# Heads' q and k and the output tiles turned in 32-row blocks by VectorE instead of TensorE

### What does this kernel compute?

```python
def _attn_ref(q, k, v, cap):
    scale = 1.0 / np.sqrt(q.shape[-1])
    scores = scale * np.matmul(q, k.transpose(0, 1, 3, 2))
    scores = cap * np.tanh(scores / cap)
    scores = scores - np.max(scores, axis=-1, keepdims=True)
    attn = np.exp(scores)
    attn = attn / (np.sum(attn, axis=-1, keepdims=True) + 1e-09)
    return np.matmul(attn, v).astype(np.float32)

def _moe_ref(x, w_in, w_out):
    h = x @ w_in
    g = np.where(h > 0.0, h, np.exp(np.minimum(h, 0.0)) - 1.0)
    return (g @ w_out).astype(np.float32)
...
    x = attn_out.transpose(0, 2, 1, 3).reshape(B * S, H * D)
    return _moe_ref(x=x, **moe_kwargs)
```

### Which lines change?

For the last two batches a head's q and k are loaded by four transfers instead of two, each into 32 partitions of 14 whole rows (3,584 bytes), q twice and k twice, shifted by 32 columns; one VectorE operation turns all 32 x 32 blocks into the PSUM bank that TensorE wrote before. The keys then stand in another order, which the splits of ScalarE and VectorE undo by their access patterns. Every output tile is turned by one VectorE operation from PSUM straight into `y_rows`, without ScalarE's copy and TensorE's transposes. The output is stored in four transfers per batch by SyncE's queue, in pieces of 32 columns (128 bytes); the last batch is stored tile by tile, each in four transfers, the last two of them by ScalarE's queue. The first two batches' q, k and v are read in another row order.

```diff
+BLK = 32
+BLOCKS = S // BLK
+QUADS = P // BLK
+TURNED = 2 * H
...
 def attention_feed_forward(nc, q, k, v, cap, w_in, w_out, out):
-    q_t = q.rearrange("b h (p c) d -> b h p c d", c=NT)
-    k_t = k.rearrange("b h (p c) d -> b h p c d", c=NT)
-    v_t = v.rearrange("b h (p c) d -> b h p c d", c=NT)
+    q_t = q.rearrange("b h (c p) d -> b h p c d", c=NT)
+    k_t = k.rearrange("b h (c p) d -> b h p c d", c=NT)
+    v_t = v.rearrange("b h (c p) d -> b h p c d", c=NT)
+    q_runs = q.rearrange("b h (i t) d -> b h i (t d)", t=BLOCKS)
+    k_runs = k.rearrange("b h (i t) d -> b h i (t d)", t=BLOCKS)
     w_in_t = w_in.rearrange("(kc p) f -> p kc f", p=P)
     w_out_t = w_out.rearrange("(kf p) c -> p kf c", p=P)
-    out_t = out.rearrange("(b p c) m -> b p c m", b=B, c=NT)
+    out_t = out.rearrange("(b i t) (c r j) -> b r i t c j", b=B, t=BLOCKS, r=QUADS, j=BLK)
...
         e_sb = [sb(f"e_sb{i}", [P, S]) for i in range(2)]
         g_hi = sb("g_hi", [P, KF, S], F32R)
         g_lo = sb("g_lo", [P, KF, S], F32R)
-        y_cols = [sb(f"y_cols{i}", [P, S]) for i in range(2)]
-        y_rows = sb("y_rows", [T, NT, DM])
+        y_rows = sb("y_rows", [P, BLOCKS, CO, BLK])
...
             return slice(0, D) if i == 0 else slice(D, P)
+        def qk_rows(i):
+            return qk_nat[i][0:T, 0:NT * 2 * D].rearrange("p (c a d) -> p c a d", c=NT, a=2)
+        def loads_before(n):
+            late = max(n - TURNED, 0) // 2
+            return 32 * (n // 2 - late) + 16 * QUADS * late
+        def keys_of(n, rows):
+            if n < TURNED:
+                return rows
+            return rows.rearrange("d (t c e) -> d c e t", c=NT, t=BLOCKS)
+        def keys_in_order(n, rows):
+            if n < TURNED:
+                return rows
+            return rows.rearrange("d (c e t) -> d c e t", c=NT, t=BLOCKS)
+        def store_batch(eng, m, r):
+            return eng.dma_start(out_t[m, r].rearrange("i t c j -> i (t c) j"),
+                                 y_rows[r * BLK:(r + 1) * BLK, :, :, :].rearrange("i t c j -> i (t c) j"))
+        def store_tile(eng, m, c, r):
+            return eng.dma_start(out_t[m, r, :, :, c], y_rows[r * BLK:(r + 1) * BLK, :, c, :])
         def w_cols(w):
...
                 b, s, i = n // H, n % H, n % 2
                 wait(sp, qk_transposed, n - 1)
-                for a, src in enumerate((q_t, k_t)):
-                    sp.dma_start(qk_nat[i][:, :, a, :], src[b, s]).then_inc(qk_loaded[i], 16)
+                if n < TURNED:
+                    for a, src in enumerate((q_t, k_t)):
+                        sp.dma_start(qk_rows(i)[:, :, a, :], src[b, s]).then_inc(qk_loaded[i], 16)
+                    return
+                for r in range(QUADS):
+                    src = q_runs if r < 2 else k_runs
+                    at = BLK * (1 - r % 2)
+                    sp.dma_start(qk_nat[i][r * BLK:(r + 1) * BLK, at:at + BLOCKS * D], src[b, s]).then_inc(qk_loaded[i], 16)
             def load_v(n):
...
                         load_qk(n + 3)
                     if n + 1 < TOTAL:
                         load_v(n + 1)
+                    if b > 1 and 1 <= s <= QUADS:
+                        sp.wait_ge(y_rows_ready, (b - 1) * CO)
+                        store_batch(sp, b - 2, s - 1).then_inc(out_stored, 16)
                     for gap in gaps_of(b)[s]:
                         for item in gap:
                             weights(b - 1, item)
-            for tiles, cols in ((CO - 1, slice(0, DM - P)), (CO, slice(DM - P, DM))):
-                sp.wait_ge(y_rows_ready, (B - 1) * CO + tiles)
-                sp.dma_start(out_t[B - 1][:, :, cols], y_rows[:, :, cols]).then_inc(last_stored, 16)
-            sp.wait_ge(last_stored, 32)
-            sp.wait_ge(out_stored, 32 * (B - 1))
+            for c in range(CO):
+                sp.wait_ge(y_rows_ready, (B - 1) * CO + c + 1)
+                for r in range(QUADS if c < CO - 1 else QUADS // 2):
+                    store_tile(sp, B - 1, c, r).then_inc(last_stored, 16)
+            sp.wait_ge(last_stored, 16 * QUADS * CO)
+            sp.wait_ge(out_stored, 16 * QUADS * (B - 1))
         @block.tensor
...
                 if quarter % 2:
                     last.then_inc(chunk_done, 1)
-            def turn(m, c):
-                pe.wait_ge(y_copied, m * CO + c + 1)
-                for t in range(NT):
-                    last = nc.tensor.transpose(acc_ps[c % 2][0:T, t * P:(t + 1) * P],
-                                               y_cols[c % 2][:, t * T:(t + 1) * T], ident[:, :])
-                last.then_inc(y_turned, 1)
             def gap(b, items):
                 if items == [("h", 0), ("h", 1)]:
...
                 i, turned = n % 2, turned_of(n)
                 act.wait_ge(qk_transposed, n + 1)
                 wait(act, scores_ready, 2 * (n - 1))
-                nc.scalar.copy(k_stack[i][D:P, :], turned[D:P, 0:S]).then_inc(k_hi_ready, 1)
+                nc.scalar.copy(keys_in_order(n, k_stack[i][D:P, :]), keys_of(n, turned[D:P, 0:S])).then_inc(k_hi_ready, 1)
                 last = nc.scalar.copy(q_his[i][0:D, :], turned[0:D, 0:S])
                 if n >= H:
                     last = nc.scalar.copy(q_his[i][D:P, :], turned[0:D, 0:S])
...
                 act.wait_ge(neg_ready, a + 1)
                 nc.scalar.activation(e[:, :], e[:, :], ACT.Exp, scale=-1.0).then_inc(e_ready, 1)
-            def copy_y(m, c):
-                act.wait_ge(chunk_done, m * CHUNKS + KF + 2 * c + 2)
-                if c >= 2:
-                    act.wait_ge(y_turned, m * CO + c - 1)
-                nc.scalar.copy(y_cols[c % 2][:, :], acc_ps[c % 2][:, 0:S]).then_inc(y_copied, 1)
             def gap(b, items):
                 for item in items:
                     chunk = ahead(b - 1, item, LEAD)
...
                         copy_den(b * PAIRS + s // 2 - 1)
                     gap(b, plan[s][2])
+            act.wait_ge(y_rows_ready, B * CO)
+            for r in range(QUADS // 2, QUADS):
+                store_tile(act, B - 1, CO - 1, r).then_inc(last_stored, 16)
         @block.vector
         def _(dve):
...
                 i, turned = n % 2, turned_of(n)
                 dve.wait_ge(k_hi_ready, n + 1)
-                nc.vector.tensor_sub(k_stack[i][0:D, :], turned[D:P, 0:S],
-                                     k_stack[i][D:P, :].bitcast(F32)).then_inc(k_lo_ready, 1)
+                nc.vector.tensor_sub(keys_in_order(n, k_stack[i][0:D, :]), keys_of(n, turned[D:P, 0:S]),
+                                     keys_in_order(n, k_stack[i][D:P, :]).bitcast(F32)).then_inc(k_lo_ready, 1)
                 dve.wait_ge(q_hi_ready, n + 1)
                 for rows in (slice(0, D), slice(D, P)):
                     last = nc.vector.tensor_sub(q_los[i][rows, :], turned[0:D, 0:S],
                                                 q_his[i][0:D, :].bitcast(F32))
                 last.then_inc(q_lo_ready, 1)
+            def turn_qk(n):
+                i = n % 2
+                dve.wait_ge(qk_loaded[i], loads_before(n) + 16 * QUADS)
+                dve.wait_ge(q_lo_ready, n)
+                rows = qk_nat[i][:, BLK:BLK + BLOCKS * D].rearrange("p (t e) -> p t e", e=D)[:, :, 0:BLK]
+                nc.vector.transpose(t_ps[:, 0:S].rearrange("p (t i) -> p t i", i=BLK), rows).then_inc(qk_transposed, 1)
             def split_v(n):
...
                 dve.wait_ge(g_hi_ready, a + 1)
                 nc.vector.tensor_sub(g_lo[:, t, :], e[:, :], g_hi[:, t, :].bitcast(F32)).then_inc(g_ready, 1)
-            def copy_rows(m, c):
+            def turn_rows(m, c):
                 if c == 0:
-                    wait(dve, out_stored, 32 * m)
-                dve.wait_ge(y_turned, m * CO + c + 1)
-                nc.vector.tensor_copy(y_rows[:, :, c * P:(c + 1) * P],
-                                      acc_ps[c % 2][0:T, :].rearrange("p (t c) -> p t c", t=NT)).then_inc(y_rows_ready, 1)
+                    wait(dve, out_stored, 16 * QUADS * m)
+                dve.wait_ge(chunk_done, m * CHUNKS + KF + 2 * c + 2)
+                acc = acc_ps[c % 2][:, 0:S]
+                columns = (acc.rearrange("p (t i) -> p t i", i=BLK) if m * H >= TURNED
+                           else acc.rearrange("p (i t) -> p t i", t=BLOCKS))
+                nc.vector.transpose(y_rows[:, :, c, :], columns).then_inc(y_rows_ready, 1)
             def low_weights(w):
...
                     n, j = b * H + s, s // 2 - 1
                     if b == B:
                         if s == 0:
-                            copy_rows(b - 2, CO - 1)
+                            turn_rows(b - 2, CO - 1)
                         for items in plan[s]:
                             gap(b, items)
                         continue
                     if H < n < TOTAL - 1:
                         split_qk(n + 1)
+                    if TURNED <= n + 2 < TOTAL:
+                        turn_qk(n + 2)
                     if s == 0 and b > 1:
-                        copy_rows(b - 2, CO - 1)
```

(35 more changed lines are left out.)

### Where does the old version spend its time?

How to read it: one execution, slowest core, us unless ns; L and a number is a source line. 1 busy time by engine, 2 the same in 40 slices (tenths; PEclk the granted TensorE clock), 3 DMA queues, 4 the chain that set the end, 5 groups by cost and what they waited for, 6 DMA issues and landing times.

```text
span 709.1 us, 9708 instructions
## 1 busy us (share of the span) xinstructions
PE 695.4 (98%) x3451; PEld 613.9 (87%) x3451; DVE 521.7 (74%) x833; ACT 475.2 (67%) x659; POOL 69.7 (10%) x105
## 2 busy tenths in 40 slices
PE   7999999999999999999999999999999999999997
PEld 5665799888899999999999999999999989999996
DVE  4898999998998888789775978788877774442000
ACT  6999699899877487888877548888876632331000
POOL 4432100001110000001010000001101000000000
PEclk9999999999999999999999999999999999999999
DMA  6356377898688675566566375558574446566542
GB/s 145 78 149 163 125 239 261 258 293 270 214 248 256 212 226 194 172 224 191 179 170 209 112 231 198 159 165 263 166 217 136 170 154 221 211 233 251 209 177 79
DMA packets 120543, 138.79 MB, mean 196 GB/s; under 512 B 70840, under 2 KB 96272, under 8 KB 114352
## 3 DMA queue, kind: packets, MB, share of 16 engines
q1 hardware_dynamic: 116304, 130.93, 57.4%
q0 software_dynamic: 3264, 7.02, 3.4%
q10 hardware_dynamic: 928, 0.23, 0.1%
HBM read 107.39 MB, written 30.76 MB: 195 GB/s over the span
## 4 chain that ended last, share of the span: by engine, by line
PE 84%; DVE 11%; issue 2%; ACT 2%; DMA 1%; SPq 0%; POOL 0%; DVEq 0%; POOLq 0%; ACTq 0%
PE acc_ps L450 19%; PE acc_ps L449 19%; PE acc_ps L451 19%; PE o_ps L401 4%; PE s_ps L380 4%; PE s_ps L386 4%; PE o_ps L422 3%; PE o_ps L426 3%; DVE w_pair L884 2%; PE t_ps L364 2%; DVE prob_lo L765 2%; PE acc_ps L533 2%; DVE e_sb L865 1%; DVE q_los L746 1%; PE den_ps L440 1%
## 5 line engine op out<-in xcount | busy, mean ns | idle before, releaser
L449 PE MATMUL acc_ps<-g_hi,w_pair 128*128 128x448 f32 x384 | 141.0, 367 | 0.0
L450 PE MATMUL acc_ps<-g_lo,w_pair 128*128 128x448 f32 x384 | 140.8, 367 | 0.0
L451 PE MATMUL acc_ps<-g_hi,w_pair 128*128 128x448 f32 x384 | 140.7, 366 | 0.0
L449 PE MATMUL acc_ps<-x_hi,w_pair 128*128 128x448 f32 x379 | 139.7, 369 | 1.0 <-DVE e_sb L865 1.0
L451 PE MATMUL acc_ps<-x_hi,w_pair 128*128 128x448 f32 x379 | 138.8, 366 | 0.0
L450 PE MATMUL acc_ps<-x_lo,w_pair 128*128 128x448 f32 x379 | 138.8, 366 | 0.0
L625 ACT ACTIVATE prob<-s_ps,tanh_scale 112x896 f32<-112x896 f32 x78 | 78.2, 1002 | 20.4 <-PE s_ps L386 20.3
L628 ACT ACTIVATE prob<-prob,cap_sb 112x896 f32<-112x896 f32 x84 | 87.8, 1046 | 2.7
L674 ACT ACTIVATE e_sb<-acc_ps 128x448 f32<-128x448 f32 x64 | 34.6, 541 | 78.9 <-PE acc_ps L451 66.1
L765 DVE TENSOR_TENSOR prob_lo<-prob,prob_hi 112x896 fp32r<-112x896 f32 x72 | 78.1, 1084 | 1.9 <-ACT prob_hi L636 1.6
L449 PEld LDWEIGHTS acc_ps<-x_hi,w_pair 128*128 128x128 f32 x379 | 71.2, 188 | 8.6 <-DVE w_pair L884 1.3
(11 more groups left out here) (90 smaller groups left out, 1088.0 us busy)
## 6 DMA issues: line engine op xcount, KB each, us to landing
w_pair<-w_split SPq DMA_DIRECT2D x48, 768.0 KB, 4.9
w_pair<-w_split SPq DMA_DIRECT2D x36, 1024.0 KB, 5.0
w_split<-w_pair SPq DMA_DIRECT2D x16, 768.0 KB, 5.2
w_split<-w_pair SPq DMA_DIRECT2D x12, 1024.0 KB, 7.8
w_raw<-in_moe_w_in SPq DMA_DIRECT2D x16, 384.0 KB, 3.9
w_raw<-in_moe_w_out SPq DMA_DIRECT2D x12, 512.0 KB, 5.8
qk_nat<-in_q SPq DMA_DIRECT2D x48, 112.0 KB, 3.1
v_nat<-in_v SPq DMA_DIRECT2D x48, 112.0 KB, 3.1
```

The source lines that it names most:

```text
L449: nc.tensor.matmul(acc[:, 0:S], wh, rows_hi(a), start=first and a == 0, stop=False)
L450: nc.tensor.matmul(acc[:, 0:S], wh, rows_lo(a), start=False, stop=False)
L451: last = nc.tensor.matmul(acc[:, 0:S], wl, rows_hi(a), start=False, stop=final and a == blocks[-1])
```

### What were the times without the change?

| what | before |
|---|---|
| time, median of 3 (lowest, highest) | 711.68 us (710.56, 713.41) |
| the profiled execution's own time | 710.93 us |
| its span | 709.1 us |
| TensorE matmul busy | 695.4 us (98%) |
| VectorE busy | 521.7 us (74%) |
| ScalarE busy | 475.2 us (67%) |
| GpSimd busy | 69.7 us (10%) |
| granted TensorE clock | 0.999 of full speed |
| DMA moved | 138.79 MB in 120,543 packets, 70,840 of them under 512 bytes |

### Did it help?

New time over old: 0.9766, so faster.

| what | before | after |
|---|---|---|
| time, median of four (lowest, highest) | 711.82 us (710.56, 713.41) | 695.15 us (694.75, 695.87) |
| ratio, 95% interval | | 0.9766 [0.9744, 0.9787] |
| span of the profiled execution | 709.1 us | 692.9 us |
| TensorE matmul busy | 695.4 us (98%) | 676.4 us (98%) |
| VectorE busy | 521.7 us (74%) | 534.8 us (77%) |

The kernel became faster by 16.7 us; the spans differ by 16.2 us. TensorE is still the engine that never rests, and lost 19.0 us of busy time; VectorE gained 13.1.

The account below looks back on a forecast made before the run. TensorE's full queue was taken to set the end from 200 us on. Removing 9.4 us of q/k groups and 10.1 us of output turns takes 19.5 off 711.7; allowing 1.5 us for waits gives 693.5 us, range 688 to 704.

Parts of the forecast that it names:

- TensorE sets the end, and what leaves its queue leaves the time: From 200 us on, TensorE is busy for all of a 40 us stretch; work removed from its queue shortens the time.
- The price of a group: TensorE's queue: 24 q/k groups of 0.39 us make 9.4 us, 23 output turns of 0.44 us make 10.1 us.
- Waits behind VectorE cost 1.5 us: VectorE, 36 of 38 us filled per 40 us: 1.5 us allowed for short stalls and the second batch's loss together.
- The halves were simply added: Gains of the q/k transposes, 9.4 us, and of the output turns, 10.1 us, were summed to 19.5 us.
- The second batch gives part of its gain away: VectorE has less room in the second batch, so part of the first six turns is lost; within the 1.5 us.
- The tail comes out even: Last output tile: copy, turn and copy become one VectorE operation, but the store splits into four small-packet transfers; counted as even.
- The small packets do not show: Stores in 128-byte packets, 16 ns each, hold the queue 3 us; weight fetches have three chunks of lead, so nothing shows.
- The way to a slower kernel: Store packets taking 56 ns hold the queue 9.4 us, overrun twelve heads by 4.2 us each; near 742 us; slower 0.07.
- The sum: 19.5 us off 711.7 gives 692 us; with 1.5 us allowed for stalls and the second batch, 693.5 us.

### Why was the prediction right?

The main cause of the outcome is that the transposes left TensorE's queue, which sets the pace from 200 us to the end. When 96 matmuls of 0.204 us, about what the 48 groups of transposes had taken there, were put back into it and the rest of the change was kept, the kernel took 710.72 us instead of 695.15, within 0.2% of the 712.3 us of the kernel before. So the fewer copies, ScalarE's relief and the stores' other queue, net of the waits that stayed, moved the time by 0.3% at most (ratio 0.9969 to 0.9992).

**TensorE sets the end, and what leaves its queue leaves the time.** Right. With the output tiles alone turned by VectorE the kernel took 700.5 us, with q and k alone 703.0 us.

**The price of a group, 0.39 us for a head's q and k and 0.44 us for an output tile, read from starts and not from the lengths of records.** Right in size. The forecast for 24 heads was 9.4 us; q and k alone measured 9.3, net of 2.0 us of new waits at the last tiles. For 23 tiles it was 10.1 us; the tiles alone measured 11.8, and the tail, which they shorten, gave 0.9 in the trace of the whole change. That is right to a microsecond or two; the four runs of each of these two kernels spread by 1.4 to 1.5 us.

**Waits behind VectorE cost 1.5 us.** The forecast allowed this for short stalls behind a fuller VectorE and for what the second batch loses, and it was sized too small. From 200 us on, TensorE waited 4.4 us for VectorE in the trace after (5.1 from start to start, since overlapping records hide 0.17 us of each of the four waits), where it had waited for ScalarE's column copy alone before. The forecast took VectorE's load as the measure (36 us of work in 38), and the load came out below that, 35.2 of 40 in the stretch from 320 us. But 2.8 of the 4.4 us were the order of its queue: at a new batch it split and turned the next heads' q and k before it freed the accumulator with the last output tile. With that tile turned first, the kernel took 690.8 us, the hidden chunks of the second and of the third feed-forward took 1.6 us less each, and TensorE was busy for all of the two stretches of 40 us in which it had waited 1.4 us each. The lesson of the missed term is that a full engine was looked for, and a place in line was there.

**The halves were simply added.** Alone they gained 11.8 and 9.3 us, together 16.7, or 17.2 against the runs of the kernel before beside which the halves were measured. So the whole lacks 3.9 us of their sum. TensorE's waits for VectorE after 200 us account for 1.9 of that: 0.5 us with the tiles' turn alone on VectorE, 2.0 with the q/k turn alone, 4.4 with both. The other 2 us stay open.

**The second batch gives part of its gain away.** Right in kind: TensorE waited 2.0 us for the low part of a row sum near 167 us instead of 1.4, and 1.2 us for the low part of a probability block from 236 us on, in a stretch where VectorE was busy 37.8 of 40 us. This second wait, one of the four above, stayed (1.4 us) when the last tile was turned first.

**The tail comes out even.** It gained 0.9 us: from the end of TensorE's last product to the end of the span it took 4.2 us instead of 5.1. Copy, turn and copy (0.53, 0.65 and 0.69 us by their records) became one turn of 0.65, and the four store transfers, split over two queues, landed after 2.1 to 2.4 us instead of 2.7, but were issued two behind each other.

**The small packets do not show.** Right; TensorE waited for no weight fetch from 200 us on after the change, and weight fetches landed after 5.2 us instead of 4.9 and 5.0. The packet of 128 bytes was priced at 16 ns of one engine; over the last tile's four transfers it took 12 (37% of 16 engines in 3.9 us for 1,856 packets). The way to a slower kernel, packets of 56 ns each that hold the queue for 9.4 us per store, was far off: in mid-kernel a whole store of 2,688 such packets landed 6.7 us after its issue.

**The sum.** Forecast 19.5 - 1.5, with 693.5 as the likeliest time; measured 695.15. By the spans: 19.5 of queue time, less 4.4 us of new waits, plus 0.9 from the tail and 0.6 from a wait for a column copy that is gone, makes 16.6 where 16.2 were measured; with the waits taken from start to start (5.1 new, 0.8 gone) it makes 16.1. Waits before 200 us, where TensorE was not full, came down from 8.6 to 7.8 us and are left out. That the forecast came within 2 us is in part luck: the waits were some 3 us larger than allowed, and the tail and the column copy's wait, both counted as nothing, gave half of that back.

The chain of waits on the page after the change gives TensorE only 61% (before: 84%) and 23% to "issue". It runs through GpSimd's long waits for denominators between 134 and 337 us, work that is early and off the path. The windows and TensorE's own waits were the views to go by.

### What carries over to other kernels?

Where TensorE is busy for whole windows, price a transpose by the distance between the starts of its neighbours and multiply; here 19.5 us left the queue and 16.2 us were gained, most of the rest going into new waits. Then look for the place where the receiving engine now frees a buffer that TensorE needs next, and put that operation at the head of its queue: the load of that engine does not show this wait, and here it was worth some 3 us with no work added or removed. Measure the halves of a change apart and together: what the whole lacks of their sum points at waits that only the two together bring, of which half was found here.

### What did the hardware show?

VectorE's turn of 128 x 448 float32 elements in 32 x 32 blocks took 0.660 us from SBUF to PSUM and 0.64 us (0.59 to 0.65) from PSUM to SBUF, close to the 0.62 us of its other operations with 448 elements. The source columns of the PSUM turn lie 14 elements apart for the first two batches and side by side for the last two; both took 0.63 to 0.65 us for most tiles.

```profile
L920 DVE STREAM_TRANSPOSE y_rows<-acc_ps 128x448 f32<-128x448 f32 x24 | 15.4, 641 | 52.5 <-PE acc_ps L501 52.2
...
L788 DVE STREAM_TRANSPOSE t_ps<-qk_nat 128x448 f32<-128x448 f32 x24 | 15.8, 660 | 2.5
```

The Trainium skill, "VectorE: DVE Perf Modes", section "The three transpose paths", says that VectorE turns 32 x 32 blocks independently of each other and not one full 128 x 128. This case's loads (q and k twice, shifted by 32 columns) and its stores in pieces of 32 columns are laid out for such blocks; the trace gives only the times of the turns, 0.66 and 0.64 us, and does not show the blocks.

Small stores were cheaper than feared per packet and dearer per byte. The last tile's store was 448 packets of 512 bytes before, at 28 ns of one engine each (25.8% of 16 engines in 3.1 us for 464 packets), and is 1,792 packets of 128 bytes now, at 12 ns: 1.8 times the engine time for the same bytes. The DMA view of the last 3.9 us of after:

```profile
DMA packets 1856, 0.23 MB, mean 59 GB/s; under 512 B 1856, under 2 KB 1856, under 8 KB 1856
...
q10 hardware_dynamic: 928, 0.11, 18.3%
q1 hardware_dynamic: 928, 0.11, 18.3%
```

The Trainium skill, "DMA: Bandwidth & Descriptors", section "Specifications", gives 512 bytes as the least size for full rate, and a read-modify-write below it. The trace agrees that the smaller packets move less per engine time (128 bytes in 12 ns, 512 in 28); where the full rate begins, and whether a read belongs to it, no run here shows.
